# A decay attention with two mixture layers behind it: TensorE's products of an attention unit regrouped by array tile, the bonus computed token-wise in one step, and the last pairs' products of the output merged into one block

### Which function is being tuned?

```python
# r, k, v, w: (4, 8, 768, 48); u: (8, 48)
for t in range(S):
    kt, vt, rt, wt = (k[:, :, t], v[:, :, t], r[:, :, t], w[:, :, t])
    cur = np.einsum('bhd,bhe->bhde', u[None] * kt, vt)
    y[:, :, t] = np.einsum('bhd,bhde->bhe', rt, state + cur)
    state = wt[:, :, :, None] * state + np.einsum('bhd,bhe->bhde', kt, vt)
# x = y with tokens first: (3072, 384)
logits = x @ phi                                  # phi: (384, 32)
d = softmax(logits, over tokens); c = softmax(logits, over slots)
slot_input = (d.T @ x).reshape(8, 4, 384)
slot_out[e] = np.maximum(slot_input[e] @ w1[e], 0.0) @ w2[e]   # w1: (8, 384, 1024)
x = c @ slot_out                                  # (3072, 384)
out = ((x @ w_a) * (x @ w_b)) @ w_out             # w_a, w_b: (384, 1536)
```

### What does the change do?

- The bonus of a unit takes the elementwise product r*k as the stationary operand and the two columns of `u` of a head pair as the moving one, which gives it with tokens on the partitions at once. The transpose on TensorE and the copy on ScalarE before it are gone. The result lies in the bank of the transposed x, and the logits move to the bank of the transposed keys.
- In a unit TensorE does the 64x64 products (scores, state, decay sums), then the full-array ones (x transposed, bonus, keys transposed), then the 64x64 ones again (attend, carried state). The bonus is computed one unit ahead, and no longer two. The logits of a block of time stand at the end of the next block's first unit.
- ScalarE, VectorE and GpSimd do their steps in another order to suit.
- In the output the block of the last pairs has the high parts in a unit's own rows and the low parts in the rows of its neighbour, so that one product gives what two gave: a unit takes 13 products and not 14. The low parts are written by four VectorE instructions on 32 partitions each, once for every four units, and not by one on 128.

The diff, without the declarations of semaphores and one wait that only changes its name:

```diff
@@ -116,10 +116,9 @@
             s_odd = sb1("s_odd", 2, HP, D)
             s_sum = sb1("s_sum", 2, HP, D)
-            bonT = sb1("bonT", 2, P)
             bon = sb1("bon", 2, H)
             gain = sb1("gain", 4, HP, 2)
-            u_blk = sb1("u_blk", HP, RW)
+            u_blk = sb1("u_blk", HP, 2)
             tri = sb1("tri", 2, CW)
@@ -182,12 +181,14 @@
             c_hi = sb3("c_hi", 2, GT, P, dt=F32R)
             c_lo = sb3("c_lo", 2, GT, P, dt=F32R)
-            cl_hi = sb3("cl_hi", 2, P, dt=F32R)
-            cl_lo = sb3("cl_lo", 2, P, dt=F32R)
+            cl = sb3("cl", 2, 2, P, dt=F32R)
             o_sb = sb3("o_sb", B, DM)
             qq = sb3("qq", QB, NPAIR + NS)
             rowsel = sb3("rowsel", P // HALF)
-            sb3("skip_a", EW - 4 * NPAIR - 4 * P - B * DM - QB * (NPAIR + NS) - P // HALF)
+            pairsel = sb3("pairsel", 2)
+            sb3("skip_a", EW - 4 * NPAIR - 4 * P - B * DM - QB * (NPAIR + NS) - P // HALF - 2)
 
@@ -313,8 +312,9 @@
         cum = cum2[:, :, 0:HP * CW]
         e_pos = cum.rearrange("p i (j t) -> p i j t", t=CW)
-        bonT_ps = cum2[:, 0, 320:320 + P]
-        bon_ps = cum2[:, 1, 320:320 + P]
+        bon_ps = MB[:, DM:DM + H]
+        logits_ps = YB[:, 0:P]
 
@@ -504,13 +504,13 @@
             decayed_keys(0)
             bonus_products(1)
-            bonus_products(2)
-            for n in range(NT):
-                if n + 1 < NT:
-                    decayed_keys(n + 1)
-                if n + 3 < NT:
-                    bonus_products(n + 3)
-                bonus_out(n)
+            decayed_keys(1)
+            bonus_out(0)
+            for n in range(NT - 1):
+                if n + 2 < NT:
+                    decayed_keys(n + 2)
+                    bonus_products(n + 2)
+                bonus_out(n + 1)
 
@@ -557,34 +557,20 @@
             def boundary_products(n):
                 act.wait_ge(pe_sums, n + 1)
-                act.wait_ge(pe_bon, n)
                 if n >= 2:
                     act.wait_ge(kk_done, n - 1)
                 s.activation(e_neg[:, n % 2], cum, ACT.Exp, scale=-1.0).then_inc(e_neg_done, 1)
                 if n >= 4:
                     act.wait_ge(s_even_done, min(n - 3, NT - B))
                 s.activation(gain[:, n % 4].rearrange("p a c -> p c a"), e_pos[:, :, :, TC], ACT.Exp).then_inc(gain_done, 1)
-                if n >= 1:
-                    bonus_kept(n)
-                    bonus_tokenwise(n - 1)
                 act.wait_ge(gain_done, n + 1)
                 s.activation(cum, cum, ACT.Exp).then_inc(exp_done, 1)
-                if n == 0:
-                    bonus_kept(n)
-            def bonus_kept(n):
-                act.wait_ge(pe_bonT, n + 1)
-                if n >= 2:
-                    act.wait_ge(pe_bon, n - 1)
-                s.activation(bonT[:, n % 2], bonT_ps if n > 0 else A0[:, 0:P], ACT.Copy).then_inc(bonT_done, 1)
 
             def bonus_tokenwise(n):
                 act.wait_ge(pe_bon, n + 1)
                 if n >= 2:
                     act.wait_ge(z_done, n - 1)
-                s.activation(bon[:, n % 2].rearrange("p (a h) -> p a h", h=2),
-                             bon_ps.rearrange("p (a i) -> p a i", i=RW)[:, :, 0:2], ACT.Copy).then_inc(bon_done, 1)
+                s.activation(bon[:, n % 2], bon_ps, ACT.Copy).then_inc(bon_done, 1)
 
@@ -597,13 +583,15 @@
             def keep_xT(n):
                 act.wait_ge(pe_xT, n + 1)
+                act.wait_ge(pe_bon, min(n + 3, NT))
                 if n >= XTB:
                     act.wait_ge(pe_logits, (n - XTB) // B + 1)
                 s.activation(xT[n % XTB], MB[:, 0:DM], ACT.Copy).then_inc(xT_done, 1)
 
             def logits_out(q):
                 act.wait_ge(pe_logits, q + 1)
-                s.activation(lgT[:, q], MB[:, DM:DM + P], ACT.Copy).then_inc(lgT_done, 1)
+                s.activation(lgT[:, q], logits_ps, ACT.Copy).then_inc(lgT_done, 1)
 
@@ -613,24 +601,24 @@
             log_decay(1)
             boundary_products(0)
+            bonus_tokenwise(0)
             keys_tokenwise(0)
+            boundary_products(1)
             log_decay(2)
-            boundary_products(1)
-            for n in range(NT + 2):
-                if n % B == 1 and n > 1:
-                    logits_out(n // B - 1)
-                if 1 <= n <= NT:
-                    keep_x(n - 1)
+            for n in range(NT + 1):
+                if n + 2 < NT:
+                    boundary_products(n + 2)
+                if n >= 1:
+                    keep_xT(n - 1)
                 if n + 1 < NT:
                     keys_tokenwise(n + 1)
-                if n + 2 < NT:
-                    boundary_products(n + 2)
-                elif n + 1 < NT:
                     bonus_tokenwise(n + 1)
-                if 1 <= n <= NT:
-                    keep_xT(n - 1)
                 if n + 3 < NT:
                     log_decay(n + 3)
+                if n >= 1:
+                    keep_x(n - 1)
+                if n % B == 0 and n > 0:
+                    logits_out(n // B - 1)
 
@@ -692,10 +680,10 @@
                 s.activation(gl_hi, bank[GT + 1][:, 0:DM], ACT.Copy).then_inc(g_hi_done, 1)
                 act.wait_ge(g_hi_done, GT + 1)
-                act.wait_ge(rowsel_done, 1)
-                for b in range(B):
-                    s.activation(g_hi[:, GT + b], gl_hi.bitcast(F32), ACT.Copy, scale=rowsel[:, 2 * b:2 * b + 1]).then_inc(g_hi_done, 1)
+                act.wait_ge(rowsel_done, 2)
+                for i in range(B // 2):
+                    s.activation(g_hi[:, GT + i], gl_hi.bitcast(F32), ACT.Copy, scale=pairsel[:, i:i + 1]).then_inc(g_hi_done, 1)
 
@@ -707,7 +695,7 @@
                 if b % B == 0:
 
-                    s.activation(cl_hi[:, b // B].unsqueeze(1), lgT[:, bass.ds(2 * q + b // B, 1), :], ACT.Copy).then_inc(cl_hi_done, 1)
+                    s.activation(cl[:, b // B], lgT[:, bass.ds(2 * q + b // B, 1), :].to_broadcast([P, 2, P]), ACT.Copy).then_inc(cl_hi_done, 1)
 
@@ -798,16 +786,15 @@
 
             decayed_queries(0)
-            for n in range(NT + 1):
-                if n + 1 < NT:
-                    decayed_queries(n + 1)
-                if n >= 1:
-                    keep_x(n - 1)
-                if n < NT:
-                    causal(n)
-                    next_state(n)
+            decayed_queries(1)
+            for n in range(NT):
+                causal(n)
+                next_state(n)
                 if 1 <= n <= NT - B:
                     carry_state(n - 1)
+                if n + 2 < NT:
+                    decayed_queries(n + 2)
+                keep_x(n)
 
@@ -877,6 +864,9 @@
             ve.tensor_copy(soT.rearrange("p k s -> p (k s)"), RB[:, 0:KT * NS]).then_inc(soT_done, 1)
             ve.tensor_reduce(rowsel, ident[:, :].rearrange("p (c j) -> p c j", j=HALF), AX_X, ALU.add).then_inc(rowsel_done, 1)
+            dve.wait_ge(rowsel_done, 1)
+            by_pair = rowsel.rearrange("p (i u s) -> p i u s", u=2, s=2)
+            ve.tensor_tensor(pairsel, by_pair[:, :, 0, 0], by_pair[:, :, 1, 0], ALU.add).then_inc(rowsel_done, 1)
             dve.wait_ge(pe_ab, 2)
@@ -922,8 +912,8 @@
                 for b in range(B):
 
-                    dve.wait_ge(g_hi_done, GT + b + 2)
-                    ve.scalar_tensor_tensor(g_lo[:, GT + b], gl_lo, rowsel[:, 2 * b + 1:2 * b + 2], g_hi[:, GT + b].bitcast(F32),
+                    dve.wait_ge(g_hi_done, GT + b // 2 + 2)
+                    ve.scalar_tensor_tensor(g_lo[:, GT + b], gl_lo, rowsel[:, 2 * b + 1:2 * b + 2], g_hi[:, GT + b // 2].bitcast(F32),
                                             ALU.mult, ALU.add).then_inc(g_lo_done, 1)
@@ -937,8 +927,10 @@
                 if b % B == 0:
                     dve.wait_ge(cl_hi_done, 2 * q + b // B + 1)
-                    ve.tensor_tensor(cl_lo[:, b // B].unsqueeze(1), lgT[:, bass.ds(2 * q + b // B, 1), :],
-                                     cl_hi[:, b // B].bitcast(F32).unsqueeze(1), ALU.subtract).then_inc(cl_lo_done, 1)
+                    for unit in range(B):
+                        own, other = slice(NS * unit, NS * (unit + 1)), slice(NS * (unit ^ 1), NS * (unit ^ 1) + NS)
+                        ve.tensor_tensor(cl[other, b // B, unit % 2].unsqueeze(1), lgT[own, bass.ds(2 * q + b // B, 1), :],
+                                         cl[own, b // B, unit % 2].bitcast(F32).unsqueeze(1), ALU.subtract).then_inc(cl_lo_done, 1)
 
@@ -971,33 +963,26 @@
             def decay_sums(q, b):
                 n = q * B + b
-                now, last, first = held(n + 1), held(n), held(n - 1)
+                now, last = held(n + 1), held(n)
                 static_wait()
                 pe.wait_ge(lnw_done, now)
                 if not isinstance(n, int) or n >= 1:
                     pe.wait_ge(rr_done, last)
                     pe.wait_ge(gain_done, last)
-                if not isinstance(n, int) or n >= 2:
-                    pe.wait_ge(bonT_done, last)
```

(75 more changed lines are left out.)

### What did one profiled run look like?

How to read it: one execution, slowest core, us unless ns; L and a number is a source line. 1 busy time by engine, 2 the same in 40 slices (tenths; PEclk the granted TensorE clock), 3 DMA queues, 4 the chain that set the end, 5 groups by cost and what they waited for, 6 DMA issues and landing times.

```text
span 306.0 us, 12844 instructions
## 1 busy us (share of the span) xinstructions
PE 279.6 (91%) x5414; PEld 216.2 (71%) x5414; DVE 140.7 (46%) x282; ACT 133.4 (44%) x332; POOL 127.3 (42%) x144
## 2 busy tenths in 40 slices
PE   8497789999999999998589999868999999999995
PEld 7375668878888878787345565434555499999995
DVE  1144144655565564636563242339854353332220
ACT  3444356665757657662342222130000465444442
POOL 4754445756564656541178887126441000000000
PEclk9689799999999999999999999997999999999999
DMA  7827378888978998917942999940000012222222
GB/s 254 310 60 256 117 254 267 286 312 261 337 273 280 308 311 283 325 66 267 381 174 58 338 378 412 398 175 0 0 2 0 0 54 77 78 80 77 83 95 79
DMA packets 28489, 59.42 MB, mean 194 GB/s; under 512 B 2480, under 2 KB 21552, under 8 KB 28464
## 3 DMA queue, kind: packets, MB, share of 16 engines
q1 hardware_dynamic: 28464, 59.11, 55.4%
HBM read 54.38 MB, written 4.72 MB: 193 GB/s over the span
## 4 chain that ended last, share of the span: by engine, by line
PE 86%; DVE 3%; issue 3%; DMA 2%; POOL 2%; ACT 1%; SPq 1%; DVEq 0%; POOLq 0%
PE bank L958 21%; PE cum L958 18%; PE xp L958 18%; PE sc L958 14%; PE bank L1033 5%; PE bank L1068 4%; DMA w_in<-in_w_dram 2%; PE bank L1156 2%; PE cum L1000 2%; PE xp L1156 1%; POOL cc L528 1%; PE sc L1197 1%; POOL q L544 1%; DVE qq L904 1%; SPq L372 0%
## 5 line engine op out<-in xcount | busy, mean ns | idle before, releaser
L488 POOL TENSOR_TENSOR kk<-rk_in,e_neg 128x512 f32<-128x512 f32 x24 | 28.3, 1178 | 51.3 <-ACT e_neg L563 51.3
L763 DVE TENSOR_TENSOR rr<-rk_in,cum 128x512 f32<-128x512 f32 x24 | 16.5, 688 | 63.4 <-PE xp L958 53.6
L494 POOL TENSOR_TENSOR rkT<-rk_in 128x512 f32<-128x512 f32 x24 | 30.6, 1275 | 7.9 <-DMA rk_in<-in_rk_dram 7.7
L958 PE MATMUL bank<-g_hi,c_hi 128*128 128x384 f32 x96 | 32.2, 335 | 0.0
L958 PE MATMUL bank<-g_hi,c_lo 128*128 128x384 f32 x96 | 32.1, 334 | 0.0
L958 PE MATMUL bank<-g_lo,c_hi 128*128 128x384 f32 x96 | 32.1, 334 | 0.0
L528 POOL TENSOR_TENSOR cc<-c_row 128x512 f32<-128x512 f32 x24 | 27.5, 1144 | 11.1 <-ACT c_row L642 5.4
L958 PE MATMUL xp<-v_in,att 64*64 64x48 f32 x768 | 27.2, 220 | 1.3 <-DVE att L778 1.0
L958 PEld LDWEIGHTS xp<-v_in,att 64*64 64x64 f32 x768 | 24.3, 134 | 4.3 <-issue 1.6
L936 DVE TENSOR_TENSOR c_lo<-ccT_a,c_hi 128x512 fp32r<-128x512 f32 x18 | 12.4, 691 | 30.8 <-ACT c_hi L707 30.8
L544 POOL TENSOR_TENSOR q<-bT,aT 128x512 f32<-128x512 f32 x12 | 15.6, 1301 | 23.2 <-DVE qq L904 11.7
(11 more groups left out here) (172 smaller groups left out, 596.4 us busy)
## 6 DMA issues: line engine op xcount, KB each, us to landing
rk_in<-in_rk_dram SPq DMA_DIRECT2D x24, 512.0 KB, 4.2
w_early<-in_moe_w_dram SPq DMA_DIRECT2D x12, 512.0 KB, 5.9
w_early<-in_moe_w_dram SPq DMA_DIRECT2D x8, 768.0 KB, 6.7
w_late<-in_moe_w_dram SPq DMA_DIRECT2D x4, 1536.0 KB, 8.4
w_early<-in_moe_w_dram SPq DMA_DIRECT2D x4, 1536.0 KB, 10.1
w_in<-in_w_dram SPq DMA_DIRECT2D x24, 192.0 KB, 3.3
v_in<-in_v_dram SPq DMA_DIRECT2D x24, 192.0 KB, 5.1
out_dram<-o_sb SPq DMA_DIRECT2D x24, 192.0 KB, 1.9
```

Source lines behind the costliest of these rows:

```text
L488: g.tensor_tensor(by_chunk(kk[:, n % 2]), by_chunk(rk_in[:, n % RKB, 1]), dec, ALU.mult).then_inc(kk_done, 1)
L494: g.tensor_tensor(rkT[:, n % 2], rk_in[:, n % RKB, 0], rk_in[:, n % RKB, 1], ALU.mult).then_inc(rk_done, 1)
L763: ve.tensor_tensor(by_chunk(rr[:, n % 2]), by_chunk(rk_in[:, n % RKB, 0]), e_pos[:, :, :, 0:TC], ALU.mult).then_inc(rr_done, 1)
L958: return t_.matmul(o, lhsT, rhs, start=start, stop=stop, skip_group_check=True)
```

### How long did it take before?

| | us |
|---|---|
| time, median of 3 runs (lowest, highest) | 308.44 (307.13, 309.61) |
| the profiled execution's own time | 307.7 |
| its span | 306.0 |
| TensorE busy in the span | 279.6 (91%) |
| VectorE, ScalarE, GpSimd busy in the span | 140.7, 133.4, 127.3 |
| attention, 20 to 140 us: TensorE busy | 113.56 of 120 |
| the same stretch: VectorE, ScalarE, GpSimd busy | 65.30, 72.50, 67.75 |
| the same stretch: mean busy share of the DMA engines, GB/s | 0.76, 255 |
| experts and pair sums, 140 to 230 us: TensorE busy | 78.62 of 90 |
| end of the pair sums and start of the output, 230 to 262 us: TensorE busy | 32.00 of 32 |
| output, 262 to 306 us: TensorE busy | 40.88 of 44 |
| mean granted TensorE clock, 12 to 20 us; 20 to 140 us; 230 to 306 us | 0.66; 0.99; 1.00 |

### Did it help?

Slower: a run takes 5.8% more time than it did.

| | before | after |
|---|---|---|
| time, median, us | 307.78 (304.17 to 309.61, 4 runs) | 325.64 (321.88 to 327.75, 4 runs) |
| ratio | | 1.058 (95% interval 1.050 to 1.066) |
| span of the profiled execution, us | 306.0 | 324.8 |
| TensorE busy, us | 279.6 | 289.8 |
| mean granted TensorE clock of the span | 0.978 | 0.937 |

The account below looks back on a forecast made before the run. TensorE was taken to bound both changed stretches, attention and output. From 308.4 us, 6.5 us less in the attention and 3.9 us less in the output gave 298.0; predicted 298.2 us, range 294.5 to 302.5.

Parts of the forecast that it names:

- 6.5 us less in the attention: Attention: one full-array group instead of three saves 0.27 us a unit, times 24, 6.5 us.
- 3.9 us less in the output: Output: one product less at 0.17 us in each of 24 units, 4.1 us; 3.9 net of added VectorE steps.
- 0.27 us less: Attention, each unit: full-array work falls from 1.67 to 1.40 us; at the bound for the bonus products nothing is saved.
- TensorE bounds both stretches: Attention and output: TensorE is busy almost throughout, so what its order saves there is saved at the end.
- A change of tile costs 0.15 us, and one full-array group saves two: Attention: going from 64x64 products to the full array and back costs 0.15 us; a unit's three groups become one.
- The price of a bonus product: Attention: no row has its shape; estimated 0.06 us each, 0.5 us for the eight of a unit.
- the bound of 0.107 us: Attention: a transpose loads as much and moves 128 columns, 0.107 us; at that price eight bonus products take 0.85 us.
- The way to slower that had been named: Attention: bonus loads at 0.145 us, tile changes free, bonus 1.16 us for 0.62, total 317.5 us; slower overall given 0.05.
- New waits look unlikely: Attention: VectorE adds the last result 1.2 us into the unit, while earlier products keep TensorE busy 1.4 to 1.5 us.
- The start stays: Start of the kernel: it waits for loads and was expected not to change.
- for a few tenths: Output's start: three more small VectorE steps ahead of g's low parts may hold the first unit a few tenths of a us.

### Why was the prediction wrong?

The forecast was 298.2 us (294.5 to 302.5), as 6.5 us less in the attention and 3.9 us less in the output; measured were 325.64 us where the kernel before took 307.78. The main cause is the attention: its units 0 to 22 took 143.41 us for 127.36, 16.1 of the 18.8 us by which the profiled executions differ. Three things make this up. The new bonus is dearer than the old one: alone, in the order of before, it took 318.84 us for 307.63 in all, and 136.73 us in these units. The new order puts two of TensorE's steps right behind what they wait for, where other products had stood in between. And the first four units ran longer at the lower clock. With the decay sums moved in between attend and the carried state, and the steps of the other engines reordered to suit, both waits are gone, two groups of products overlap, and these units took 126.53 us; the whole took 311.54 us, 1.005 of the kernel before beside it instead of 1.058. In a steady unit the forecast had 0.27 us less and 0.41 us more was measured; the price of the bonus and the waits, 0.35 us each, have about equal parts in that miss.

1. **TensorE bounds both stretches: right.** Every wait and every dearer product showed at the end.
2. **A change of tile costs 0.15 us, and one full-array group saves two: right.** A steady unit of the changed kernel has 1.76 us of full-array work. The kernel before had 1.68, and with the new bonus in its old order it would have 1.68 + 0.37 = 2.05, so the grouping saves 0.29 us of a unit. The Trainium skill, TensorEngine Tiling (Array Packing), Key Properties, says that a change of the tiling mode drains the engine; this trace agrees, with 0.26 us for a lone transpose against about 0.107 us for each further one.
3. **The price of a bonus product, an estimate of 0.06 us: mis-sized.** It is 0.10 us, 0.81 us for eight, which is the bound of 0.107 us that the forecast had from the transposes and set aside. The moving columns are not what it pays for: with 32 of them for 2 the eight took the same 0.81 us. The Trainium skill, TensorE: Matmul & The Clock Gate, LDWEIGHTS (loading the stationary operand), has the time of a load as the number of its columns over 1.2 GHz. An estimate by that page is 0.107 us for 128 columns. The products start 0.101 us apart, near that, but this trace's own records of these loads last 0.19 us each (median of 192) and overlap one another; so that the load sets the spacing is inferred and not shown. At this price the group takes as long as the three of before, and the 6.5 us are gone: the measured loss of this term is 0.08 us of a unit. The way to slower that had been named (0.145 us a load, changes of tile for nothing, 317.5 us) is not what happened: a load was 0.101 us, and a change of tile did cost 0.15.
4. **"New waits look unlikely": the step that failed.** The forecast checked one new neighbourhood, the result that has to be added before x is transposed, and that one did hold, with other sizes than it had: in the kernel before the unit's first product starts at 79.58 us and not at 79.82, so a unit took 5.27 us and not 5.03 (5.22 in the mean of four), VectorE ended the addition 1.45 us into it and not 1.2, and scores, state and decay sums take 1.67 us and not 1.4 to 1.5. It did not check the other two. The carried state adds into what attend has written and so waits for its end; the transposes of x had filled that time, and now 1.29 us lie between the two starts for 1.06, 0.23 us in every unit. The decay sums write the bank that VectorE's decayed queries still read; the transposes of the keys had stood ahead of them, and now the decay sums start 0.25 us late in every second unit. Together about 0.35 us of a unit.
5. **The sum of a steady unit.** Bonus +0.37, grouping -0.29, waits +0.35: 0.43 us, where four units measured 22.55 us for 20.90, 0.41 us each. Over units 4 to 22 that is 8 of the 8.9 us measured; unit 4 ran in part at the lower clock.
6. **"The start stays": wrong, and not fully explained.** Units 0 to 3 took 7.15 us more, and 0.41 us each explains 1.6. TensorE's granted clock has two levels, 1.2 and 2.4 GHz, and stood at the lower one for longer. The first row of each kernel is units 0 to 3, the others are stretches from 12 us on (us, busy and instructions of each engine, then the clock, the DMA share and GB/s), first of the kernel before, then of the kernel after:

```profile
14.19:43.15 28.96, 23.54 (x702) 19.32 (x702) 9.93 (x23) 12.61 (x34) 13.51 (x13) 0.88 0.47 156
12.00:20.00 8.00, 5.65 (x154) 4.78 (x156) 2.00 (x4) 3.53 (x13) 3.85 (x5) 0.66 0.28 99
20.00:34.00 14.00, 9.74 (x343) 7.86 (x340) 5.37 (x12) 5.55 (x16) 5.83 (x6) 1.00 0.62 210
34.00:52.00 18.00, 17.00 (x542) 13.92 (x540) 8.88 (x20) 9.82 (x28) 9.64 (x9) 0.91 0.67 217
```

```profile
13.63:49.74 36.11, 30.64 (x698) 28.12 (x698) 9.42 (x21) 11.93 (x30) 12.99 (x12) 0.64 0.41 132
12.00:20.00 8.00, 6.37 (x124) 5.95 (x126) 1.53 (x4) 1.99 (x6) 3.23 (x4) 0.50 0.24 89
20.00:34.00 14.00, 12.04 (x341) 11.05 (x338) 5.38 (x12) 6.53 (x17) 6.42 (x6) 0.84 0.64 206
34.00:52.00 18.00, 14.49 (x331) 13.41 (x333) 4.04 (x9) 3.41 (x9) 4.17 (x5) 0.53 0.43 137
```

   In these units TensorE's idle time is the same (5.42 us before, 5.47 after), and its busy time is 7.10 us longer at a clock of 0.64 for 0.88: they lost their time to the lower level, and not to more waiting. A stretch of 18 us at 0.53 was 17 us at the lower level. Summed over the stretches from 12 to 52 us that is 29 us after and 9 before, and while it lasts attend takes 2.11 us for 1.29. Both kernels have two long idle times there, in the first pass of the loop, put down to issue. Before, they were 1.19 and 2.88 us; the clock fell once, after the second (0.65 in 34 to 36 us), and was back at 38 us. After, they were 2.09 and 2.04 us; the clock fell after the first (0.65 in 34 to 36 us), was still low through the second, and came back only between 50 and 52 us. Why it stays low for longer in the changed kernel is open. With 32 moving columns for 2 in the bonus the clock did not come back (a mean over the span of 0.936 to 0.957, against 0.921 to 0.947 after and 0.955 to 0.978 before), and with the decay sums moved it was 0.934 to 0.966. Behind the attention the pair sums took 1.94 us more: 1.0 us of it went with a lower clock in the first of them (0.59 for 0.70), which the kernel before with the output's part alone shows too, and 0.9 us is the wait for g.
7. **The output, 3.9 us less: the product's price was right, the wait was missed.** A product less is 0.17 us, and a steady group of four units would fall from 9.70 to 9.02 us. It rose to 9.94 to 10.13, since four VectorE instructions on 32 partitions take 1.23 us where one on 128 took 0.28, and TensorE waited for them at the first product of every fourth unit, though only the thirteenth reads them. The output's part alone took 310.82 us for 307.63, and its output stage 62.7 us; with the wait moved down to the product that reads them the stage took 57.8 us, where the kernel before takes 61.7. The forecast had seen the added VectorE steps, but only ahead of g at the stage's start, for a few tenths, where the wait took 0.8 us.

### What carries over to other kernels?

A regrouping of an in-order engine's work is to be priced by neighbours: for each step that moves, and for each that loses what stood ahead of it, name what it waits for and count the work that is left in between. A product with few moving columns is priced from a row of its own shape or, where there is none, at the bound of a product with a stationary operand of the same size; what looks like less arithmetic is not less time. Put a wait right before the first instruction that reads the data, and before small instructions replace a large one, count them by their number, not by their size.

### What did the runs show of the hardware?

- Float32 products with a stationary operand of 128x128 started 0.10 us apart with 2 moving columns and with 32 alike.
- 64x64 products of two steps can overlap when they are neighbours: attend and the decay sums took 1.40 us next to each other and 1.92 apart, of which 0.23 is the wait between attend and the carried state.
- A VectorE instruction of 32 partitions by 128 took 0.28 us (four in a row 1.23), as did one of 128 partitions by 128.
